# First pair's operands in a new order, a third of the first tile's products in the next block, and operand addresses at multiples of 512 bytes

## What was changed

Attention, first pair: q and k have semaphores of their own, and ScalarE takes q first and the gates' exponential last. VectorE in GpSimd's place subtracts the low parts of pair 0. The SyncE queue issues the stack transfers of head 0 as each part comes, with the two kL transfers of head 0 on ScalarE's queue, then the load of k for pair 1, then head 1's transfers with the load of q for pair 1 between them. In all pairs TensorE waits for the stacks of one head instead of both. First MLP tile: the second of its three column parts of products runs at the start of the MLP's block and not at the end of the attention's. Addresses: the large float32r operands of the MLP and the experts are put at multiples of 512 bytes by gap tiles.

```diff
+        def operand(name, shape, dt=F32R, line=LINE):          # LINE = 512
+            gap = -(-(-nc.sbuf_base // 32) * 32) % line
+            if gap:
+                sb(f"{name}_gap", [P, gap], U8)
+            return sb(name, shape, dt)
...
+            def stack_rows(a, dst, first, second):
+                to, head = dst[0][a], slice(a * D, (a + 1) * D)
+                for rows, src in ((slice(0, D), first), (slice(D, P), second)):
+                    if src is not None:
+                        sp.dma_start(to[rows, 0:S].bitcast(F32), src[head, :].bitcast(F32)).then_inc(qk_stacked[a], 16)
+
+            def stack_first():
+                sp.wait_ge(qk_high, 1)
+                stack_rows(0, q_st, qH, None)
+                sp.wait_ge(qk_high, 2)
+                stack_rows(0, kH_st, kH, kH)
+                sp.wait_ge(split_chain, 1)
+                stack_rows(0, q_st, None, qL)
+                sp.wait_ge(qk_split, 1)
+                load_k(1)
+                stack_rows(1, q_st, qH, qL)
+                load_q(1)
+                stack_rows(1, kH_st, kH, kH)
+                stack_rows(1, kL_st, kL, kL)
...
-            load_qk(0)
+            load_q(0)
+            load_k(0)
             load_v(0)
-            sp.wait_ge(pads_ready, PADS)
             for n in range(-1, PAIRS):
-                if n + 1 < PAIRS:
+                if n + 1 == 0:
+                    stack_first()
+                elif n + 1 < PAIRS:
                     stack_qk(n + 1)
...
-                if a == 0 and i == 0:
-                    pe.wait_ge(qk_stacked, 16 * QK_STACKS * (n + 1))
+                if i == 0:
+                    pe.wait_ge(qk_stacked[a], 16 * QK_STACKS * (n + 1))
...
-            for c in range(2):
-                gated_products(pe, sh, c, c).then_inc(sh["gv_done"], 1)
+            gated_products(pe, sh, 0, 0).then_inc(sh["gv_done"], 1)
...
+            def stack_low_k():
+                act.wait_ge(qk_split, 1)
+                for rows in (slice(0, D), slice(D, P)):
+                    act.dma_start(kL_st[0][0][rows, 0:S].bitcast(F32), kL[0:D, :].bitcast(F32)
+                                  ).then_inc(qk_stacked[0], 16)
+
-            act.wait_ge(pads_ready, PADS)
+            high_q(0)
             scale_k(0)
-            high_q(0)
             high_k(0)
             phi_negative(0)
+            stack_low_k()
             phi_exponent(0)
             high_phi(0)
+            gate_exponent()
+            act.wait_ge(pads_ready, PADS)
...
+            def split_first():
+                dve.wait_ge(qk_high, 1)
+                dve.tensor_tensor(qL[:, :], q_raw[:, :], qH[:, :].bitcast(F32), ALU.subtract).then_inc(split_chain, 1)
+                dve.wait_ge(qk_high, 2)
+                dve.tensor_tensor(kL[:, :], k_raw[:, :], kH[:, :].bitcast(F32), ALU.subtract).then_inc(qk_split, 1)
...
# MLP: woH, woL, sH, sL by operand(); hid and yT behind the other tiles
             def body(t, par, it):
                 prev = not is_tile(t, 0)
+                products(t, 1, par)
                 if prev:
-                    products(t, 1, par)
                     turn_y(t - 1, 1 - par)
...
# experts: wL, cxH, cxL, hH, hL by operand(); gaps ahead of ident, of gvH (wH lies at the
# same address) and of the early tiles
-                                             ("xH", tile, F32R, "qH"), ("xL", tile, F32R, "qL"),
-                                             ("wo_raw", [P, 2, 2, H * D], F32, "kH")):
+                                             ("xH", tile, F32R, "qH"), ("xL", tile, F32R, "kH"),
+                                             ("wo_raw", [P, 2, 2, H * D], F32, "kL")):
```

More of the change, by code:

```diff
@@ L8 @@
 I32 = mybir.dt.int32
+U8 = mybir.dt.uint8
 ALU = mybir.AluOpType
@@ L23 @@
 INF = float("inf")
+LINE = 512
 def when(engine, sem, count):
@@ L123, in attention_program @@
         heads_out = [pb(f"heads_out{i}", [P, 512]) for i in range(2)]
-        qk_loaded = sem("qk_loaded")
+        q_loaded = sem("q_loaded")
+        k_loaded = sem("k_loaded")
         v_loaded = sem("v_loaded")
@@ L141, in attention_program @@
         phi_split = sem("phi_split")
-        qk_stacked = sem("qk_stacked")
+        qk_stacked = [sem(f"qk_stacked{a}") for a in range(2)]
         phi_stacked = sem("phi_stacked")
@@ L160, in attention_program @@
         block = ctx.enter_context(nc.Block())
-        QK_STACKS, PHI_STACKS = 12, 4
+        QK_STACKS, PHI_STACKS = 6, 4
         GV_FROM = 2
@@ L174, in _, with load_q @@
         def _(sp):
-            def load_qk(n):
+            def load_q(n):
                 if n > 0:
@@ L178, in load_qk, with load_k @@
                     sp.wait_ge(phi_ready, n)
-                sp.dma_start(q_raw[:, :], q_pairs[n]).then_inc(qk_loaded, 16)
-                sp.dma_start(k_raw[:, :], k_pairs[n]).then_inc(qk_loaded, 16)
+                sp.dma_start(q_raw[:, :], q_pairs[n]).then_inc(q_loaded, 16)
+            def load_k(n):
+                if n > 0:
+                    sp.wait_ge(qk_split, n)
+                sp.dma_start(k_raw[:, :], k_pairs[n]).then_inc(k_loaded, 16)
             def load_v(n):
@@ L195, in stack_qk @@
                         to = dst[n % 2][a]
-                        sp.dma_start(to[0:D, 0:S].bitcast(F32), first[head, :].bitcast(F32)).then_inc(qk_stacked, 16)
-                        sp.dma_start(to[D:P, 0:S].bitcast(F32), second[head, :].bitcast(F32)).then_inc(qk_stacked, 16)
+                        sp.dma_start(to[0:D, 0:S].bitcast(F32), first[head, :].bitcast(F32)
+                                     ).then_inc(qk_stacked[a], 16)
+                        sp.dma_start(to[D:P, 0:S].bitcast(F32), second[head, :].bitcast(F32)
+                                     ).then_inc(qk_stacked[a], 16)
             def stack_phi(n):
@@ L220, in load_gv @@
                 sp.dma_start(gv_raw[:, gv_part(c)], gv_chunks[c]).then_inc(gv_loaded, 16)
-            load_qk(0)
+            load_q(0)
+            load_k(0)
             load_v(0)
-            sp.wait_ge(pads_ready, PADS)
             for n in range(-1, PAIRS):
-                if n + 1 < PAIRS:
+                if n + 1 == 0:
+                    stack_first()
+                elif n + 1 < PAIRS:
                     stack_qk(n + 1)
-                if n + 2 < PAIRS:
-                    load_qk(n + 2)
+                if 2 <= n + 2 < PAIRS:
+                    load_q(n + 2)
+                    load_k(n + 2)
                 if n + 1 < PAIRS:
@@ L244, in _ @@
                     store_x(n - 1)
-            sp.wait_ge(qk_stacked, 16 * QK_STACKS * PAIRS)
+            for a in range(2):
+                sp.wait_ge(qk_stacked[a], 16 * QK_STACKS * PAIRS)
             sp.wait_ge(phi_stacked, 16 * PHI_STACKS * PAIRS)
@@ L267, in split_qk @@
             def split_qk(n):
+                if n == 0:
+                    pool.wait_ge(qk_split, 1)
+                    return
                 pool.wait_ge(qk_high, 2 * n + 1)
@@ L402, in _ @@
             pe.wait_ge(consts_ready, 5)
+            pe.wait_ge(pads_ready, PADS)
             def turn_tile():
@@ L419, in _, with gate_exponent @@
             pe.wait_ge(sh["xn_split"], 1)
-            for c in range(2):
-                gated_products(pe, sh, c, c).then_inc(sh["gv_done"], 1)
+            gated_products(pe, sh, 0, 0).then_inc(sh["gv_done"], 1)
         @block.scalar
         def _(act):
-            act.wait_ge(beta_loaded, 16)
-            act.activation(gtmp2[:, :], gtmp[:, :], ACT.Exp, scale=-1.0).then_inc(gate_exp, 1)
+            def gate_exponent():
+                act.wait_ge(beta_loaded, 16)
+                act.activation(gtmp2[:, :], gtmp[:, :], ACT.Exp, scale=-1.0).then_inc(gate_exp, 1)
             def scale_k(n):
-                act.wait_ge(qk_loaded, 32 * (n + 1))
+                act.wait_ge(k_loaded, 16 * (n + 1))
                 act.activation(k_raw[:, :], k_raw[:, :], ACT.Copy, scale=D ** -0.5).then_inc(k_scaled, 1)
             def high_q(n):
+                act.wait_ge(q_loaded, 16 * (n + 1))
                 if n > 0:
-                    act.wait_ge(qk_stacked, 16 * QK_STACKS * n)
+                    for a in range(2):
+                        act.wait_ge(qk_stacked[a], 16 * QK_STACKS * n)
                 act.activation(qH[:, :], q_raw[:, :], ACT.Copy).then_inc(qk_high, 1)
@@ L537, in _, with gate_values @@
                 dve.memset(probs[i][:, S:W], 0.0).then_inc(pads_ready, 1)
[L538 to L544, removed]
+            def gate_values():
+                dve.wait_ge(gate_chain, 2)
+                dve.wait_ge(gate_exp, 1)
+                dve.tensor_scalar(gtmp2[:, :], gtmp2[:, :], 1.0, None, ALU.add).then_inc(gate_chain, 1)
+                dve.wait_ge(gate_chain, 3)
+                dve.reciprocal(gates[:, :, 1], gtmp2[:, :]).then_inc(gate_chain, 1)
+                dve.wait_ge(gate_chain, 4)
+                dve.tensor_scalar(gates[:, :, 0], gates[:, :, 1], -1.0, 1.0, ALU.mult, ALU.add).then_inc(gate_chain, 1)
```

(45 more changed lines are left out.)

## The computation

```python
# attention: B, H, S, D = 4, 8, 576, 64
scores = q @ k.T / sqrt(D)                      # causal
local  = softmax(scores) @ v
q_p    = phi(q)                                 # phi(x) = where(x > 0, x, exp(x) - 1) + 1
mem    = (q_p @ M_prev) / (q_p @ z_prev + 1e-6)
g      = sigmoid(beta)[per head]
x      = g * mem + (1 - g) * local              # 2304 tokens x 512
# gated MLP: d_ff = 1536
xn = x / rms(x) * rms_g
y  = (silu(xn @ w_gate) * (xn @ w_val)) @ w_out
# experts: 8 of them, F = 1024
e   = argmax(y @ w_router)                      # one expert per token
out = gate_weight * sigmoid(y @ w_output_gate)[e] * (relu(y @ w1[e]) @ w2[e])
```

## Baseline

| what | before |
|---|---|
| time, median of 3 runs | 1178.3 us (1178.02 to 1178.84) |
| profiled execution, its own time | 1177.61 us |
| its span in the profile | 1175.5 us |
| TensorE busy (PE) | 1084.3 us, 92% of the span |
| VectorE, ScalarE, GpSimd busy | 579.1, 444.1, 481.9 us |
| mean granted TensorE clock | 0.98 of full |
| page, DMA issues: load of q, load of k, stack of kL | 3.8, 5.1, 3.0 us from issue to landing |
| timeline, first phi_e sum of pair 1 (VectorE, 128x576) | 0.78 us |

### One profiled run, no edit

The page is one execution under the profiler, slowest core; times in us unless marked ns, Lnnn a source line. Parts: engine busy times, 40 slices in busy tenths (PEclk is TensorE's granted clock), DMA queues, the critical chain, the costliest instruction groups (busy, mean ns, idle before and its releaser), DMA issues. The chain is left out here.

```text
span 1175.5 us, 19096 instructions
## 1 busy us (share of the span) xinstructions
PE 1084.3 (92%) x6132; PEld 913.0 (78%) x6132; DVE 579.1 (49%) x1240; ACT 444.1 (38%) x919; POOL 481.9 (41%) x516
## 2 busy tenths in 40 slices
PE   1999999999989999999999999999199999999996
PEld 0888888888878888888888888887178888888885
DVE  1789888889553333333333333333371428580510
ACT  2777777777342112211122111211144433444332
POOL 3678888887300000000000000000145768886752
PEclk9999999999989999999999999999589999999999
DMA  6799999998120000000000000003172535662100
GB/s 146 180 240 246 224 242 264 232 239 204 57 94 19 19 19 19 18 18 18 18 18 18 21 26 26 9 9 142 69 241 75 176 111 180 202 209 78 56 26 0
DMA packets 66956, 123.68 MB, mean 105 GB/s; under 512 B 9946, under 2 KB 21506, under 8 KB 66886
## 3 DMA queue, kind: packets, MB, share of 16 engines
q1 hardware_dynamic: 62278, 111.27, 33.6%
q0 software_dynamic: 4608, 11.51, 3.2%
HBM read 70.60 MB, written 16.23 MB: 74 GB/s over the span
## 5 line engine op out<-in xcount | busy, mean ns | idle before, releaser
L824 POOL DMA_INDIRECT idlist<-ids,pos x18 | 18.9, 1051 | 442.9 <-DVE pos L1058 442.9
L1003 DVE TENSOR_TENSOR gs<-scores,sig 128x512 f32<-128x512 f32 x54 | 37.4, 692 | 237.0 <-ACT sig L934 236.9
L934 ACT ACTIVATE sig<-scores 128x512 f32<-128x512 f32 x54 | 32.3, 598 | 239.8 <-PE scores L65 239.8
L396 PE MATMUL heads_out<-v_hl,pTH 128*128 128x208 f32 x480 | 121.5, 287 | 0.0
L398 PE MATMUL heads_out<-v_hl,pTL 128*128 128x208 f32 x480 | 115.5, 275 | 0.0
L1484 DVE CAST wH<-w_raw 128x1024 fp32r<-128x1024 f32 x56 | 49.3, 881 | 128.6 <-PE ph L1332 84.8
L1491 DVE TENSOR_TENSOR wL<-w_raw,wH 128x1024 fp32r<-128x1024 f32 x64 | 92.7, 1457 | 2.0 <-ACT wH L1412 2.0
L398 PEld LDWEIGHTS heads_out<-v_hl,pTL 128*128 128x128 f32 x480 | 92.3, 192 | 0.0
L396 PEld LDWEIGHTS heads_out<-v_hl,pTH 128*128 128x128 f32 x480 | 92.2, 192 | 0.0
L375 PE MATMUL turned<-ident,probs 128*128 128x128 f32 (+1 forms) x480 | 75.7, 266 | 16.5 <-DVE pTL L571 15.0
L870 PE MATMUL py<-woH,sH 128*128 128x512 f32 x216 | 87.0, 403 | 1.7 <-DVE sL L1011 1.6
(11 more groups left out here) (198 smaller groups left out, 2845.7 us busy)
## 6 DMA issues: line engine op xcount, KB each, us to landing
w_raw<-w SPq DMA_DIRECT2D x64, 512.0 KB, 4.2
kH_st<-kH SPq DMA_DIRECT2D x64, 144.0 KB, 2.8
kL_st<-kL SPq DMA_DIRECT2D x64, 144.0 KB, 3.0
gv_raw<-gv_chunks SPq DMA_DIRECT2D x12, 512.0 KB, 5.6
v_raw<-v_pairs SPq DMA_DIRECT2D x16, 320.0 KB, 4.0
y_mid<-yr SPq DMA_DIRECT2D x18, 264.0 KB, 2.1
q_raw<-q_pairs SPq DMA_DIRECT2D x16, 288.0 KB, 3.8
k_raw<-k_pairs SPq DMA_DIRECT2D x16, 288.0 KB, 5.1
```

What stands on the lines that cost most here:

```text
L396: pe.matmul(out[:, 0:WIDE], pTH[g % 2][:, part], values, start=False, stop=False, skip_group_check=True)
```

## Expected

TensorE was taken to bound the kernel (92% of the span); 11 + 3 - 1 + 1 = 14 us, and a little of the addresses' chance, gave 1163 us, with a range of 1136 to 1168 us.

## On the chip

The kernel now needs 0.81% less time.

The changed kernel takes 1168.57 us (median of 4 runs, 1168.02 to 1169.14) beside 1178.16 us for the kernel before: ratio 0.9919, 95% interval 0.9902 to 0.9936, so 9.6 us faster. The forecast was 1163 us with a range up to 1168 us. The span of the profiled execution fell from 1175.5 to 1166.2 us.

A forecast was written before the change was run, and what follows sets the result against it.

The forecast's parts named there:

- a share for chance: Added to the 14 us: a little of the one-in-four chance that moved addresses speed TensorE's 512-column products, up to 41 us.
- the one part that was counted as nothing: Operand addresses of TensorE's 512-column products: nothing counted, since no row showed that they cause the 13 ns of extra distance.
- the wait per head: Attention: loading pair 1 early and awaiting one head takes some 3 of 5.2 us of stack waits; late phi stacks may return 1 us.
- the moved products: First MLP tile: products fill TensorE's 3.8 us wait for the first hidden part; 1 us counted, as engine meeting and load remain.
- the chance of one in four: Chance that addresses give a large part of up to 41 us, 13 ns on some 3100 products of 512 columns.
- The start: First pair of the attention: first score at about 13 us in place of 24.29 us, 11 us earlier.
- The rest of the attention follows its own pipeline and moves with it: Attention after the first score: it all moves earlier with the start, so the 11 us are kept.

## Afterwards

### Why the prediction was wrong

The direction was right, the sizes were not: 14 us by its terms and 15 us with a share for chance were forecast, 9.6 us came, and about half of them came from the one part that was counted as nothing. With the addresses changed alone the kernel took 1171.06 us beside 1177.79 us, 6.7 us less. With everything but the addresses changed it took 1173.49 us beside 1178.49 us, 5.0 us less. The sum, 11.7 us, is about what the whole change gave beside the former (11.6 us, 1166.21 against 1177.79 us), and 2 us more than in its first measurement (9.6 us). So the addresses are half of the gain or a little more, and the order of the first pair, the wait per head and the moved products together are worth 5 us where 14 us were forecast. That the repeated measurement (1166.21 us) lies inside the range is luck: what was counted gave too little, and what was counted as nothing made up for a part of it.

**Addresses.** The prediction looked for their effect in TensorE alone: products of 512 columns start 0.2265 us apart where it put 0.213 us at 2.4 GHz, and it counted nothing for the difference. The distance is 0.2265 us before and after, so that question was answered rightly, and the chance of one in four that was kept for it was for another mechanism than the one that came. What was missed is who else reads and writes those tiles. The gaps also move the attention's nine early tiles (the raw and split parts of q, k and phi), eight of which DMAs load or copy: in the built program they begin 160 bytes past a multiple of 256 before, and at a multiple after. The stack tiles that they are copied to lie off such a multiple in both, 64 and then 160 bytes past it. Per MB the DMA engines were busy 1.49% of their time from 40 to 300 us in both kernels without gaps, and 1.42% in the changed kernel and in the one with the gaps alone, 5% less. The packets of 2304 bytes, the size of a row of these copies and of the loads of q and k, took 148 and 147 ns in the mean in the two traces without gaps, and 138 to 140 ns in the six with them. With the gaps alone the DMA engines were busy 83.5% of this stretch in place of 87.7%, and the attention from the first score on took 284.8 us in place of 289.2 us: ScalarE waited 6.5 us for the loads of k before and 3.8 us with the gaps alone; in the changed order 15.3 us without gaps and 6.3 us with them (8.1 us in a second trace). That reads of the source tiles are what became cheaper is argued from the addresses; no run moved those nine tiles by themselves, and the gaps move the tiles behind them too.

The Trainium skill, page "DMA: Bandwidth & Descriptors", section "How a descriptor splits into AXI transactions", says that a transaction must start at a multiple of 256 bytes, and that a descriptor that does not start there fetches from the boundary below and pays for the unused bytes. An estimate by that page: a row of 2304 bytes (9 x 256) that starts 160 bytes past a boundary takes 10 transactions and 77 beats in place of 9 and 72, 7% more. The 4 to 6% by which the packets of 2304 bytes became shorter agree with it in sign and roughly in size. The attention's output speaks against it: the gaps move its source tiles from a multiple of 256 to 96 bytes past one, by the page, an estimate again, 19 beats in place of 16 for each of its packets of 512 bytes, and these took 27 ns with and without the gaps. So the measured gain of the addresses stands, and the page's rule is not shown to be its reason.

**The start.** The forecast was 11 us, by a transfer time of 3 us for the last stack after its issue at 9.5 us. The issue came earlier, at 6.55 us with a second one behind it, but the landing at 14.57 us: from 5 to 8 us the DMA engines moved 38 GB/s at 83% busy, 70 of these 83 points in 15 packets of GpSimd's queue, which carries the gates' small transfer, and from 8 to 15 us they ran at 100%, moving 240 GB/s, with head 1's stacks and pair 1's loads of k and q beside head 0's. Thus 9.7 us. That the gates' transfer is what slowed them was not tried.

**What follows the start.** "The rest of the attention follows its own pipeline and moves with it" was the step that failed most. The first score waits for head 0's stacks alone, but ScalarE, in order, goes on to pair 1 only when head 1's have landed, and TensorE's next exponentials stand behind that. Head 1's stacks had landed at 20.55 us; before, the last stack of either head landed at 24.29 us, only 3.7 us later. So ScalarE stood 3.75 us, and by pair 1's phi_e sum 7.4 of 9.7 us were left. A run shows how little the first score itself is worth: with TensorE made to wait for both heads it came 6.3 us later, pair 1's phi_e sum 2.4 us later, and the kernel took 1168.93 us beside 1168.57 us (ratio 0.9918 beside 0.9919, and 0.9896 in the repeated measurement).

More is lost in the rest of the attention, in which the DMA engines are busy 83 to 88% of the time. From the kernel with the gaps alone to four traces with gaps and the changed attention the first score moved by 9.0 to 10.4 us, pair 1's phi_e sum by 6.3 to 8.8 us, the first MLP product by 3.5 to 7.2 us. Without the gaps, one trace each, it was 9.7, 6.7 and 2.9 us. So single traces of the same attention differ by up to 3.7 us at its end, and smaller differences between two traces say nothing there. A reading that no run shows is that such a stretch ends when its transfers end. Why only 2.9 us remain without the gaps stays open, beyond ScalarE's longer waits for k (15.3 us).

**The wait per head.** The forecast took 3 us from the 5.2 us of waits at pair starts. With both heads awaited again the way from pair 1 to pair 15 took 245.56 us, the same as with the wait per head; TensorE's standing time only moves between the pair's start and the transposes. After the first pair it is worth nothing that the traces show.

**The moved products.** Forecast 1 us of gain. No run shows one: with both parts back in the attention's block the kernel was no slower (1164.29 us). In the first trace of the change the way from the first MLP product to the sigmoid of the second part grew from 13.8 to 15.2 us, but in the second it was 13.67 us. The difference is the clock: in the first trace TensorE's clock was granted at 0.50 of full, its level of 1.2 GHz, for 3.4 us in this stretch, after a wait of 2.2 us at the start of the block, and in the second at full. Nor did TensorE set this stretch: with the first splits of w_out ahead of that sigmoid the kernel took 1162.62 us, and TensorE's waits before the products with w_out fell from 5.4 to 1.7 us. The wait of 3.8 us that the products were to fill had been slack in front of that chain. Whether the move costs something by itself stays open, within about 4 us.

### What to carry to other kernels

A change of addresses is to be priced for every engine that touches the tiles, the DMA queues too: where the DMA engines are near 90% busy, compare their share per MB before and after, and try the rows that DMAs copy at multiples of 256 bytes, as here. An earlier start is to be priced at the first point that needs all that is loaded for it, and not at the first product: here that point, head 1's stacks, came 3.7 us earlier and the first product 9.7 us. A wait taken from TensorE came back at its next one here. Before work is moved into a gap, follow what ends the gap: here it was a chain on ScalarE and VectorE, and its first link had to move.

### What the hardware showed that was not expected

The DMA engines' busy share per MB fell by 5% through addresses alone, at about equal bytes and packets (58.82 MB in 37091 packets, 58.68 MB in 37015). The small transfer for the gates on GpSimd's queue landed 8.2 us after its issue in both kernels, and in the changed one the DMA engines were 83% busy from 5 to 8 us while they moved only 38 GB/s. TensorE's clock was granted at 0.83 of full in the mean from 310 to 320 us and again from 330 to 340 us in the changed kernel, each time with about 3.4 us at half (1.2 GHz), after standing times of 2.2 and 3.6 us; with w_out's splits moved ahead it was granted in full (2.4 GHz) in both stretches, and in the second trace of the changed kernel in the first of them, after a like wait of 2.3 us.
